# Attention and two expert layers on one core: one small fetch reordered, one slot's finish moved back, two weight splits moved, and a copy shared by two engines

## The chip, the cores and the metric

The kernel runs on one core of one Trainium2 chip. The metric is the device time of one execution in microseconds (us). One core has TensorE (PE in the rows; its weight loads are PEld), VectorE (DVE), ScalarE (ACT), GpSimd (POOL) and SyncE (SP), which here only starts transfers. Each engine works through its own instructions in order, and the engines meet at semaphores.

## The reference, cut to what matters

Sizes: 4 batches, 8 heads, 576 tokens a batch, head size 64, model width 512, hidden width 2048.

```python
scores = q @ k^T / 8, causal;  a = softmax(scores);  local = a @ v
phi(x) = (x if x > 0 else exp(x) - 1) + 1
mem_ret = phi(q) @ M_prev;  mem_norm = phi(q) . z_prev + 1e-6
g = sigmoid(beta) per head
x = g * mem_ret / mem_norm + (1 - g) * local          # 2304 tokens x 512
h = x @ w_in;  x = piecewise(h) @ w_out               # first expert layer
h = x @ w_in2; out = max(0.01 h, h) @ w_out2          # second expert layer
```

## The kernel before, in words

**Attention** is cut into 32 slots. A slot is one pair of heads and one part of the queries: slots 0 to 15 take queries 0 to 319 ("short", part 0), slots 16 to 31 queries 320 to 575 ("long", part 1). Slots 0 to 7 multiply in plain float32; later slots, and the experts, split every operand into a high and a low half (suffixes h and l: `WAh`/`WAl`, `WBh`/`WBl`, `Xh`/`Xl`, `Gh`/`Gl`, `PTh`/`PTl`) and multiply three or four times. The high half is a copy on ACT, the low half a subtraction on DVE or POOL.

A slot passes through three stages, so three slots are under way at once: `front` (memory product, scores, maxima, exponentials), `back` (transposes of the weights, product with v), `last` (scaling with the norms, and the split of x that the experts read). Its chain outside PE is this:

- `memory_out` (L743, ACT) copies the memory product from PSUM to `mem`, both heads at once.
- `cut_norms` (L384, L385, SP) fetches the norm rows out of `mem` into `rn` with two small transfers. `factors` (L1010 to L1017, DVE) waits for these and for the last exponential, adds, inverts, gates and transposes.
- `send_norms` and `send_sums` (L392, L398, SP) write the result to DRAM, and `spread_factors` (L408, SP, two transfers) reads it back over all partitions.
- `scale_memory` (L1212, POOL, two instructions) multiplies the memory part, and `finish` (L1218 and L1220, POOL) makes x. Slot 3 is finished on DVE (L1091, L1098). `split_slot` (L881 on ACT, L1121 on DVE) then makes the halves for the experts, and `store_tail` (L416, SP) stores the 64 columns that belong to another chunk.

**The experts** work on x in chunks of 256 tokens, eight units to a chunk: `hidden` (L670 to L672) and `output` (L694, L695, L700) on PE, `unit` on ACT and DVE between them, and `unit` on POOL (L1291) for `Gl`. Chunk 0 needs slots 0 to 3 finished. The first six slots (`OPENING`) run by themselves. From slot 6 on each engine walks over a common tick g, eight ticks to a slot (k = g % 8), and every function call stands at a tick written by hand. Units begin at `G0 = 50`, one for four ticks. So PE's order of slots and units is fixed: unit 7's second half of `hidden` stands at g = 75, slot 9, k = 3.

The tables `FIRST_AT` and `SECOND_AT` place the splits of the remaining weight tiles at ticks. For a tile of `w_in`, ACT makes `WAh` (L868) and POOL `WAl` (L1286) at that tick. `hidden` of unit U, half a, waits for tile 2U + a of `WAl`.

Some buffers share memory, so their names in the rows differ: `PTh_raw` is the plain transposed weights, `PTl_raw` is `mem`, `bc` or `xt` of every second or third early slot, and `Rh_raw` and `xraw` are second input buffers.

In the long slots PE computes the memory product (L581), then the outer half of the scores (L534), then waits until `mem` is copied out, since the inner half of the scores goes into the same two PSUM banks:

```python
for outer in (True, False):
    if not outer:
        pe.wait_ge(mem_out, n + 1)
```

Of the kernel before, what the change touches and what calls it, by code (L numbers as in the profile page):

```python
# [13 lines left out]
PAIRS = HEADS // 2  # L14
# [99 lines left out]
OPENING = 6  # L114
# [2 lines left out]
OTHER_BANKS = 6  # L117


FIRST_AT = {51: 6, 52: 7, 59: 8, 60: 9, 61: 10, 62: 11, 67: 12, 68: 13, 69: 14, 70: 15}  # L120
SECOND_AT = {53: (4,), 54: (5,), 55: (6, 7), 61: (8,), 62: (9,), 63: (10, 11), 69: (12,), 70: (13,), 71: (14, 15)}
SECOND_LOW_AT = {48: (2, 3), 55: (4,), 57: (5, 6), 58: (7,), 63: (8,), 65: (9, 10), 66: (11,), 71: (12,), 73: (13, 14), 74: (15,)}

# [44 lines left out]
def build(nc, short, long, v_short, v_long, beta, wa1, wb1, wa2, wb2, out):  # L168
# [6 lines left out]
    with ExitStack() as ctx:  # L175
# [12 lines left out]
        def sem(name):  # L188
            return ctx.enter_context(nc.semaphore(name))
# [39 lines left out]
        q_lo, k_lo, f_lo, v_lo = (sem(x) for x in ("q_lo", "k_lo", "f_lo", "v_lo"))  # L229
        q_min, phi_exp, phi_done = sem("q_min"), sem("phi_exp"), sem("phi_done")  # L230
        s_done, max_done, p_exp = sem("s_done"), sem("max_done"), sem("p_exp")
        mem_done, mem_out, mem_scaled = sem("mem_done"), sem("mem_out"), sem("mem_scaled")
        n_cut, rn_sum, rn_inv, rn_gated, norms_sent, sums_sent, factors_in = (sem(x) for x in ("n_cut", "rn_sum", "rn_inv", "rn_gated", "norms_sent", "sums_sent", "factors_in"))
        rt_out = sem("rt_out")
        t_done, pt_hi, pt_lo = sem("t_done"), sem("pt_hi"), sem("pt_lo")
# [11 lines left out]
        def after(eng, counter, value):  # L247
            if value > 0:
                eng.wait_ge(counter, value)
# [107 lines left out]
        def _(sp):  # L357
# [21 lines left out]
            def cut_norms(n):  # L379

                w = QL[part(n)] // D
                sp.wait_ge(mem_out, n + 1)
                after(sp, rn_sum, n)
                sp.dma_start(rn[0:D, 6:6 + w], mem_place(n)[D:D + 1, 0, 0:w * D].rearrange("o (p i) -> o p i", p=D)).then_inc(n_cut, 16)  # L384
                sp.dma_start(rn[0:D, 11:11 + w], mem_place(n)[0:1, 1, 0:w * D].rearrange("o (p i) -> o p i", p=D)).then_inc(n_cut, 16)  # L385
# [37 lines left out]
            def slot(n, k):  # L423
                front, back, last = stage(n)
                if k == 0 and front is not None and OPENING + 2 <= front + 1 < SLOTS:
                    load_qkm(front + 1)
                if k == 2 and last is not None:
                    store_tail(last)
                if k == 3 and front is not None:
                    cut_norms(front)  # L430
                if k == 4 and back is not None and part(back) == 1:
                    load_tail(back)
                if k == 5 and back is not None:
                    spread_factors(back)
                if k == 6 and front is not None and front > OPENING:
                    load_v(front)
                if k == 7 and front is not None:
                    send_norms(front)
                    send_sums(front)

            def opening(n):
                front, back, last = stage(n)
                cut_norms(front)
                if n < OPENING - 2:
                    load_qkm(front + 2)
                if back is not None:
                    spread_factors(back)
                if n >= OPENING - 2:
                    load_qkm(front + 2)
                load_v(front + 1)  # L450
                send_norms(front)
                send_sums(front)
                if last is not None:
                    store_tail(last)
# [70 lines left out]
        def _(pe):  # L525
# [12 lines left out]
            def scores(n):  # L538
                if n < PLAIN:
                    pe.wait_ge(qkm_in[odd(n)], loads(n))  # L540
                    if n == 0:
                        pe.wait_ge(first_keys, 16)
                else:
                    pe.wait_ge(q_lo, split_before(n + 1))
                    pe.wait_ge(k_lo, split_before(n + 1))
                if n < OTHER_BANKS:
                    after(pe, max_done, tiles_before(n))
                else:
                    pe.wait_ge(x_sum, values_before(n - 1))
                    pe.wait_ge(pt_lo, low_before(n - 1))  # L550
                    pe.wait_ge(mem_out, n)
                    last = memory(n)
                if part(n) == 0:

                    for q0, width, col, _, _ in reversed(TILES[0]):
                        tile = both_heads(n, q0, (0, 0), width, (col // BANK, col // BANK), col % BANK)
                        if n >= OTHER_BANKS and col == BANK:
                            tile.then_inc(mem_done, 1)
                else:

                    last.then_inc(mem_done, 1)
                    for outer in (True, False):
                        if not outer:
                            pe.wait_ge(mem_out, n + 1)
                        for q0, width, col, _, _ in TILES[1]:
                            banks = (0, 1) if outer else (1, 0)
                            tile = both_heads(n, q0, [bank * width // 2 for bank in banks], width // 2, banks, col)
                tile.then_inc(s_done, 1)
# [151 lines left out]
        def _(sc):  # L720
# [18 lines left out]
            def memory_out(n):  # L739
                ql = QL[part(n)]  # L740
                sc.wait_ge(mem_done, n + 1)
                after(sc, mem_scaled, 2 * (n - 2 if n < PLAIN else n - 1))
                sc.activation(mem_place(n)[:, :, 0:ql], memory_bank(n), ACT.Copy).then_inc(mem_out, 1)  # L743

            def plain_weights(b):
                sc.wait_ge(t_done, turned_before(b) + 1)
# [39 lines left out]
            def slot(n, k):  # L786
                front, back, last = stage(n)
                coming = n + 1 if n + 1 < SLOTS else None
                if front is not None and k == 0:
                    memory_out(front)  # L790
                if front is not None and k == 1:
                    exps(front, 0)
                if k == 3 and last is not None:
                    split_slot(last)
                if k == 2 and front is not None:
                    exps(front, 1)
                split_next = coming is not None and coming >= PLAIN
                if k == 2 and split_next:
                    q_high(coming)
                if k == 3 and back is not None and back < PLAIN:  # L800
                    plain_weights(back)
                if k in (3, 4) and back is not None and back >= PLAIN:
                    weights_high(back, k - 3)
                if k == 0 and back is not None and back >= PLAIN:
                    v_high(back)
                if k == 4 and coming is not None:
                    phi_exponent(coming)
                if k == 4 and split_next:
                    k_high(coming)
                if k == 6 and back is not None and back >= PLAIN:  # L810
                    values_part(back)
                if k == 6 and split_next:
                    f_high(coming)
# [146 lines left out]
        def _(ve):  # L960
            def row_max(n, h):
                ve.wait_ge(s_done, n + 1)
                after(ve, t_done, turned_before(n - 1))
                for i, (_, width, _, at, _) in enumerate(TILES[part(n)]):
# [3 lines left out]
                    if i == 0 or beside_memory:  # L968
# [2 lines left out]
                    ve.tensor_tensor_reduce(as_score(n, prob[:, n % 2, h, at:at + width]), score_tile(n, h, i), as_score(n, mask[:, S - width:S]),  # L971
                                            -SCALE if n < PLAIN else -1.0, LIMIT, ALU.add, ALU.min, negmax[:, h, i:i + 1]).then_inc(max_done, 1)

            def plain_weights(b):
                ve.wait_ge(t_done, turned_before(b) + 2)
                after(ve, pv_done, values_before(b))
                ve.tensor_copy(PT[:, 1, 0:2 * PLAIN_COLS].rearrange("p (a c) -> p a c", a=2), At[:, 0:2, PLAIN_FROM:PLAIN_FROM + PLAIN_COLS]).then_inc(pt_lo, 1)
# [60 lines left out]
            def slot(n, k):  # L1038
                front, back, last = stage(n)
                coming = n + 1 if n + 1 < SLOTS else None  # L1040
                if front is not None and k == 0:
                    row_max(front, 0)
                    row_max(front, 1)
                if k == 1 and coming is not None:
                    least_q(coming)
                if k == 3 and last is not None:
                    split_slot(last)
                if k == 4 and back is not None and back < PLAIN:
                    plain_weights(back)
# [140 lines left out]
        def _(gp):  # L1190
# [14 lines left out]
            def scale_memory(n):  # L1205

                ql = QL[part(n)]
                gp.wait_ge(factors_in, 32 * n + 32)
                gp.wait_ge(mem_out, n + 1)
                for h in range(2):  # L1210
                    r = slice(D * h, D * h + D)
                    gp.tensor_tensor(bc_place(n)[r, 1, 0:ql], mem_place(n)[r, h, 0:ql], bc_place(n)[r, 1, 0:ql], ALU.mult).then_inc(mem_scaled, 1)  # L1212
                    gp.wait_ge(mem_scaled, 2 * n + h + 1)
# [8 lines left out]
            def slot(n, k):  # L1222
                front, back, last = stage(n)
                coming = n + 1 if n + 1 < SLOTS else None
                if k == 0 and last is not None:
                    if n == OPENING:
                        gp.wait_ge(wa_lo, 6)
                        scale_memory(last)
                    finish(last)
                if k == 0 and back is not None and back >= PLAIN:  # L1230
# [126 lines left out]
```

## Time and profile before

| | |
|---|---|
| median of 3 runs | 1013.73 us (1013.31 to 1013.98) |
| the profiled execution: its own time | 1014.41 us |
| its span, first to last instruction | 1012.6 us |
| mean granted TensorE clock | 0.998 of full |
| busy in the span | PE 992.1 us, ACT 517.0, DVE 445.2, POOL 429.8 |

The span is what the rows show. The execution's own time is 1.81 us longer than the span, and lies 0.68 us over the median of the runs.

### The profile page before, as it was taken

The page shows a single profiled execution, that of the slowest core. Times are in us where ns is not written, and L with a number is a line of the kernel's source. Part 1 is how long each engine was busy: PE and PEld are TensorE (multiplying, and loading weights), DVE is VectorE, ACT ScalarE, POOL GpSimd, SP SyncE. Part 2 cuts the span into 40 slices and gives each one's busy share as a digit, 9 for nine tenths or more (in the row PEclk, how much of TensorE's full clock was granted, in tenths as well). Part 3 has the DMA queues.
Part 4 walks back from the last instruction along what each step waited for, and adds up shares of the span by engine and source line. Part 5 has one row for each costly group of instructions (what it writes and reads, how often), then busy time and mean ns, then how long its engine had stood idle before and what let it go on. Part 6 is the DMA issues. An engine that isn't in the chain of part 4 may idle for free.

```text
span 1012.6 us, 16553 instructions
## 1 busy us (share of the span) xinstructions
PE 992.1 (98%) x6174; PEld 868.1 (86%) x6174; DVE 445.2 (44%) x1094; ACT 517.0 (51%) x1111; POOL 429.8 (42%) x382
## 2 busy tenths in 40 slices
PE   7989999999999999999999999999999999999998
PEld 4679899988999999999999998888888888888897
DVE  5768776756666666566421256112122121211111
ACT  5777677676767767676633365223222222322221
POOL 3567655656455454645432277222222222222222
PEclk9999999999999999999999999999999999999999
DMA  7664233333333333323101254000100200100010
GB/s 205 172 182 123 57 81 71 70 76 66 86 71 70 84 76 76 68 67 92 38 16 53 76 196 145 21 1 21 42 21 1 63 21 0 49 15 1 1 42 21
DMA packets 100112, 66.77 MB, mean 66 GB/s; under 512 B 76096, under 2 KB 89664, under 8 KB 100032
## 3 DMA queue, kind: packets, MB, share of 16 engines
q1 hardware_dynamic: 98720, 61.26, 23.8%
q10 hardware_dynamic: 1312, 4.46, 1.4%
q8 instruction: 49, 0.80, 0.3%
q14 instruction: 31, 0.25, 0.1%
HBM read 54.53 MB, written 11.08 MB: 65 GB/s over the span
## 4 chain that ended last, share of the span: by engine, by line
PE 86%; POOL 1%; ACT 1%; DVE 1%; issue 0%; POOLq 0%; ACTq 0%
PE Hp L672 12%; PE Hp L671 12%; PE Hp L670 12%; PE Yp L694 7%; PE Yp L695 6%; PE Yp L700 6%; PE At L700 6%; PE At L694 6%; PE At L695 6%; PE At L596 4%; PE At L621 4%; PE At L534 3%; PE At L581 1%; POOL bc L1212 0%; DVE WBl L1116 0%
## 5 line engine op out<-in xcount | busy, mean ns | idle before, releaser
L1291 POOL TENSOR_TENSOR Gl<-Gl_raw,Gh 128x512 fp32r<-128x512 f32 x144 | 191.3, 1329 | 435.5 <-ACT Gh L911 435.5
L670 PE MATMUL Hp<-Xh,WAh 128*128 128x256 f32 (+1 forms) x704 | 214.7, 305 | 0.2 <-DVE Xl L1121 0.2
L671 PE MATMUL Hp<-Xl,WAh 128*128 128x256 f32 (+1 forms) x704 | 212.6, 302 | 0.0
L672 PE MATMUL Hp<-Xh,WAl 128*128 128x256 f32 (+1 forms) x704 | 212.6, 302 | 0.0
L1137 DVE TENSOR_TENSOR Gl_raw<-Hp,Gl_raw 128x512 f32<-128x512 f32 x72 | 49.8, 692 | 297.4 <-ACT Gl_raw L903 297.4
L903 ACT ACTIVATE Gl_raw<-Hp 128x512 f32<-128x512 f32 x72 | 43.1, 598 | 230.5 <-PE Hp L672 230.5
L670 PEld LDWEIGHTS Hp<-Xh,WAh 128*128 128x128 f32 x704 | 134.0, 190 | 8.5 <-issue 0.4
L671 PEld LDWEIGHTS Hp<-Xl,WAh 128*128 128x128 f32 x704 | 134.2, 191 | 7.8
L911 ACT ACTIVATE Gh<-Gl_raw 128x512 fp32r<-128x512 f32 x144 | 90.9, 631 | 94.3 <-DVE Gl_raw L1137 52.3
L672 PEld LDWEIGHTS Hp<-Xh,WAl 128*128 128x128 f32 x704 | 134.0, 190 | 5.0
L694 PE MATMUL Yp<-WBh,Gh 128*128 128x512 f32 x320 | 132.5, 414 | 0.0
L695 PE MATMUL Yp<-WBl,Gh 128*128 128x512 f32 x320 | 125.7, 393 | 0.0
L695 PE MATMUL At<-WBl,Gh 128*128 128x512 f32 x256 | 99.6, 389 | 0.0
L694 PE MATMUL At<-WBh,Gh 128*128 128x512 f32 x256 | 99.6, 389 | 0.0
L727 ACT ACTIVATE prob<-prob,negmax 128x320 f32<-128x320 f32 (+2 forms) x160 | 87.7, 550 | 6.3 <-DVE negmax L971 6.3
L1139 DVE SCALAR_TENSOR_TENSOR Gl_raw<-Gl_raw,Hp 128x512 f32<-128x512 f32 x72 | 49.4, 686 | 93.5 <-ACT Gl_raw L907 93.2
L700 PE MATMUL Yp<-WBh,Gl 128*128 128x512 f32 x320 | 85.7, 390 | 0.0
L1193 POOL TENSOR_TENSOR Rl<-raw,Rh 128x704 fp32r<-128x704 f32 (+1 forms) x24 | 36.6, 1525 | 84.0 <-ACT Rh L768 84.0
L905 ACT ACTIVATE Gl_raw<-Hp,half 128x512 f32<-128x512 f32 x72 | 49.2, 683 | 44.2 <-PE Hp L672 44.2
L694 PEld LDWEIGHTS Yp<-WBh,Gh 128*128 128x128 f32 x320 | 60.3, 189 | 13.0 <-issue 2.0
L700 PEld LDWEIGHTS Yp<-WBh,Gl 128*128 128x128 f32 x320 | 60.1, 188 | 12.9
L695 PEld LDWEIGHTS Yp<-WBl,Gh 128*128 128x128 f32 x320 | 60.4, 189 | 9.4
(143 smaller groups left out, 1928.0 us busy)
## 6 DMA issues: line engine op xcount, KB each, us to landing
raw<-long SPq DMA_DIRECT2D x16, 480.0 KB, 4.3
WAl_raw<-w_in SPq DMA_DIRECT2D x12, 512.0 KB, 4.7
WBl_raw<-w_out SPq DMA_DIRECT2D x12, 512.0 KB, 3.8
Vs_raw<-v_long SPq DMA_DIRECT2D x16, 320.0 KB, 3.4
yT_scratch<-xraw SPq DMA_DIRECT2D x36, 128.0 KB, 2.5
prob<-yT_scratch SPq DMA_DIRECT2D x9, 512.0 KB, 4.6
out<-prob SPq DMA_DIRECT2D x34, 128.0 KB, 2.2
raw<-short SPq DMA_DIRECT2D x11, 384.0 KB, 4.4
```

The lines of the kernel that those rows point to most:

```text
L670: pe.matmul(h, WAh[:, f, j, :], xh, start=(j == 0), stop=False)
L671: pe.matmul(h, WAh[:, f, j, :], xl, start=False, stop=False)
L672: last = pe.matmul(h, WAl[:, f, j, :], xh, start=False, stop=(j == DT - 1))
L694: pe.matmul(y, gh, WBh[:, f, :], start=first, stop=False)
L695: pe.matmul(y, gh, WBl[:, f, :], start=False, stop=False)
L700: last = pe.matmul(y, gl, WBh[:, f, :], start=False, stop=(f == FT - 1))
L727: sc.activation(p, p, ACT.Exp, scale=-1.0, bias=negmax[:, h, i:i + 1], accum_out=rn[:, col[h]:col[h] + 1]).then_inc(p_exp, 1)
L905: sc.activation(a, h, ACT.Relu, scale=0.5, bias=half[:, :]).then_inc(relu_done, 1)
L911: sc.activation(Gh[:, U % 2, :], act[:, U % 2, :], ACT.Copy).then_inc(g_hi, 1)
L1137: ve.tensor_tensor(a, h, a, ALU.max).then_inc(g_done, 1)
L1139: ve.scalar_tensor_tensor(a, a, 1.0, h, ALU.min, ALU.max).then_inc(g_done, 1)
L1291: gp.tensor_tensor(Gl[:, U % 2, :], act[:, U % 2, :], Gh[:, U % 2, :].bitcast(F32), ALU.subtract).then_inc(g_lo, 1)
```

## The change

Four edits.

1. **Opening.** On SP, slot 1's `cut_norms` is issued in slot 0's round, ahead of slot 0's `send_norms` and `send_sums`.
2. **Slot 6.** The finish of slot 4's x (`scale_memory` and `finish` on POOL) moves from k = 0 to k = 3, behind unit 0's `Gl`, and waits on `g_lo` in place of `wa_lo`. Its `split_slot` on ACT and DVE moves from k = 3 to k = 6, and its `store_tail` on SP from k = 2 to k = 5. "The fifth x" is this one.
3. **Weights.** The splits of `w_in` tiles 14 and 15 move from ticks 69 and 70 (slot 8, k = 5 and 6) to 71 and 72 (slot 8, k = 7, and slot 9, k = 0).
4. **Long slots.** `memory_out` on ACT copies head 1 only. A new `memory_left` on DVE copies head 0, with its own semaphore `mem_left`, for which PE, SP and POOL wait as well as for `mem_out`.

```diff
-FIRST_AT = {51: 6, 52: 7, 59: 8, 60: 9, 61: 10, 62: 11, 67: 12, 68: 13, 69: 14, 70: 15}
+FIRST_AT = {51: 6, 52: 7, 59: 8, 60: 9, 61: 10, 62: 11, 67: 12, 68: 13, 71: 14, 72: 15}
...
                 sp.wait_ge(mem_out, n + 1)
+                after(sp, mem_left, n - PAIRS + 1)
...
-                if k == 2 and last is not None:
+                if k == (5 if n == OPENING else 2) and last is not None:
                     store_tail(last)
...
             def opening(n):
-                cut_norms(front)
+                if n != 1:
+                    cut_norms(front)
...
                 load_v(front + 1)
+                if n == 0:
+                    cut_norms(1)
                 send_norms(front)
...
                         if not outer:
+                            pe.wait_ge(mem_left, n - PAIRS + 1)
                             pe.wait_ge(mem_out, n + 1)
...
-                sc.activation(mem_place(n)[:, :, 0:ql], memory_bank(n), ACT.Copy).then_inc(mem_out, 1)
+                h = slice(part(n), 2)
+                sc.activation(mem_place(n)[:, h, 0:ql], memory_bank(n)[:, h, :], ACT.Copy).then_inc(mem_out, 1)
...
-                if k == 3 and last is not None:
+                if k == (6 if n == OPENING else 3) and last is not None:
                     split_slot(last)
...
+            def memory_left(n):
+                ve.wait_ge(mem_done, n + 1)
+                ve.wait_ge(mem_scaled, 2 * (n - 1))
+                ve.tensor_copy(mem_place(n)[:, 0, 0:QL[1]], memory_bank(n)[:, 0, :]).then_inc(mem_left, 1)
...
                 if front is not None and k == 0:
+                    if part(front) == 1:
+                        memory_left(front)
                     row_max(front, 0)
...
                 gp.wait_ge(mem_out, n + 1)
+                after(gp, mem_left, n - PAIRS + 1)
...
-                if k == 0 and last is not None:
+                if k == (3 if n == OPENING else 0) and last is not None:
                     if n == OPENING:
-                        gp.wait_ge(wa_lo, 6)
+                        gp.wait_ge(g_lo, 1)
                         scale_memory(last)
                     finish(last)
```

How the order of instructions moves, first on SP in the opening, from the load of slot 2's rows to the load of slot 2's v (`rn<-mem` are the norms, `rn_scratch` the sends, `bc<-rn_scratch` slot 0's factors). Before:

```order
L372 DMA raw<-short 128x768
L377 DMA xraw<-v_short 128x6x64
L392 DMA rn_scratch<-rnr 64x2x5
L398 DMA rn_scratch<-rt 4x32x32
L384 DMA rn<-mem 64x1x5
L385 DMA rn<-mem 64x1x5
L372 DMA Rh_raw<-short 128x768
L408 DMA bc<-rn_scratch 64x2x320 x2
L377 DMA Vs_raw<-v_short 128x6x64
```

The same place on SP after the change:

```order
L372 DMA raw<-short 128x768
L377 DMA xraw<-v_short 128x6x64
L385 DMA rn<-mem 64x1x5
L386 DMA rn<-mem 64x1x5
L393 DMA rn_scratch<-rnr 64x2x5
L399 DMA rn_scratch<-rt 4x32x32
L372 DMA Rh_raw<-short 128x768
L409 DMA bc<-rn_scratch 64x2x320 x2
L377 DMA Vs_raw<-v_short 128x6x64
```

The two fetches of slot 1's norms have passed the two sends of slot 0; nothing else there changes places.

POOL in slots 5 and 6, from the split of a weight tile pair (128x1024) on. Before:

```order
L1281 TENSOR_TENSOR WAl<-WAl_raw,WAh 128x1024
L1212 TENSOR_TENSOR bc<-mem,bc 64x320 x2
L1218 TENSOR_TENSOR xt<-xt,bc 128x320
L1220 TENSOR_TENSOR xt<-xt,bc 128x320
L1291 TENSOR_TENSOR Gl<-Gl_raw,Gh 128x512
L1286 TENSOR_TENSOR WAl<-WAl_raw,WAh 128x512 x2
```

And after:

```order
L1297 TENSOR_TENSOR WAl<-WAl_raw,WAh 128x1024
L1307 TENSOR_TENSOR Gl<-Gl_raw,Gh 128x512
L1227 TENSOR_TENSOR bc<-mem,bc 64x320 x2
L1233 TENSOR_TENSOR xt<-xt,bc 128x320
L1235 TENSOR_TENSOR xt<-xt,bc 128x320
L1302 TENSOR_TENSOR WAl<-WAl_raw,WAh 128x512 x2
```

`Gl` of unit 0 has passed the finish of slot 4, which still stands ahead of tiles 6 and 7.

POOL in slots 8 and 9, from tile 13 of `WAl` on. Before, with tile 14 in the "x2" row behind 13, and 15 after `Fl`:

```order
L1286 TENSOR_TENSOR WAl<-WAl_raw,WAh 128x512 x2
L1291 TENSOR_TENSOR Gl<-Gl_raw,Gh 128x512
L1198 TENSOR_TENSOR Fl<-phi,Fh 128x320
L1286 TENSOR_TENSOR WAl<-WAl_raw,WAh 128x512
L1212 TENSOR_TENSOR PTl_raw<-mem,PTl_raw 64x320 x2
L1218 TENSOR_TENSOR PTl_raw<-PTl_raw 128x320
L1220 TENSOR_TENSOR PTl_raw<-PTl_raw 128x320
L1203 TENSOR_TENSOR Vs<-Vs_raw,Vs 128x6x64
```

And after:

```order
L1302 TENSOR_TENSOR WAl<-WAl_raw,WAh 128x512
L1307 TENSOR_TENSOR Gl<-Gl_raw,Gh 128x512
L1212 TENSOR_TENSOR Fl<-phi,Fh 128x320
L1227 TENSOR_TENSOR PTl_raw<-mem,PTl_raw 64x320 x2
L1302 TENSOR_TENSOR WAl<-WAl_raw,WAh 128x512
L1233 TENSOR_TENSOR PTl_raw<-PTl_raw 128x320
L1235 TENSOR_TENSOR PTl_raw<-PTl_raw 128x320
L1217 TENSOR_TENSOR Vs<-Vs_raw,Vs 128x6x64
L1302 TENSOR_TENSOR WAl<-WAl_raw,WAh 128x512
```

`Gl`, `Fl` and the scaling move up, tile 14 stands behind the scaling, and tile 15 is the last of the stretch instead of the third from the middle.

## Rows read from the trace of the kernel before

**Rows 1.** The page, part 1: busy us, share of the span, instructions

```profile
PE 992.1 (98%) x6174; PEld 868.1 (86%) x6174; DVE 445.2 (44%) x1094; ACT 517.0 (51%) x1111; POOL 429.8 (42%) x382
```

**Rows 2.** Waits of PE, whole span: us in total, times, longest

```profile
PE At L609 <- DVE PTh_raw L977: 5.7, 4, 2.6
PE At L609 <- ACT PTh_raw L748: 2.3, 1, 2.3
PE At L534 <- ACT mem L743: 1.4, 2, 0.7
PE At L621 <- DVE PTh L995: 0.9, 2, 0.8
```

**Rows 3.** Timeline of the opening: start, duration, instruction, [idle before <- releaser]

```profile
11.43 0.69 ACT L743 ACTIVATE mem<-At 128x640 f32<-128x640 f32 x1
...
12.62 0.18 DVE L1010 TENSOR_TENSOR rnr<-rn,rn_tiny 128x16 f32<-128x16 f32 x1 [2.76 <-DMA rn<-mem]
...
15.45 1.50 SPq L385 DMA_DIRECT2D rn<-mem  x1
...
17.83 0.19 ACT L727 ACTIVATION_READ_ACCUMULATOR prob<-prob,negmax 128x1 f32 x1
...
20.55 0.94 DVE L1010 TENSOR_TENSOR rnr<-rn,rn_tiny 128x16 f32<-128x16 f32 x1 [2.71 <-DMA rn<-mem]
...
24.72 1.30 PE L609 MATMUL At<-PTh_raw,xraw 128*128 128x320 f32 x6 [2.62 <-DVE PTh_raw L977]
```

**Rows 4.** Windows: PE, PEld, DVE, ACT, POOL busy, clock, DMA share, GB/s

```profile
26.00:29.40 3.40, 3.40 (x17) 2.19 (x16) 2.62 (x15) 2.17 (x7) 1.15 (x2) 0.51 0.55 173
```

**Rows 5.** Timeline behind slot 3's factors, and L392's landing times

```profile
36.81 0.58 SPq L398 DMA_DIRECT2D rn_scratch<-rt  x1
...
39.35 1.26 SPq L408 DMA_DIRECT2D PTl_raw<-rn_scratch  x2
...
44.44 1.92 POOL L1212 TENSOR_TENSOR PTl_raw<-mem,PTl_raw 64x320 f32<-64x320 f32 x2 [1.66 <-issue]
...
47.92 0.39 PE L670 MATMUL Hp<-Xh,WAh 128*128 128x256 f32 x1 [0.19 <-DVE Xl L1121]
...
DMA to landing us min/median/max: 2.5/3.9/6.2
```

**Rows 6.** Timeline of slot 6, POOL, ACT and PE

```profile
55.67 2.65 POOL L1212 TENSOR_TENSOR bc<-mem,bc 64x320 f32<-64x320 f32 x2 [0.99 <-POOL WAl L1281]
...
60.23 0.42 ACT L881 ACTIVATE Xh<-xt 128x256 fp32r<-128x256 f32 x1 [2.55 <-POOL xt L1220]
...
61.39 2.41 PE L609 MATMUL At<-PTh_raw,xraw 128*128 128x320 f32 x12 [2.34 <-ACT PTh_raw L748]
```

**Rows 7.** Timeline of slots 8 and 9, POOL and PE

```profile
97.73 2.80 POOL L1286 TENSOR_TENSOR WAl<-WAl_raw,WAh 128x512 fp32r<-128x512 f32 x2 [0.21 <-ACT WAh L868]
...
101.98 0.85 POOL L1198 TENSOR_TENSOR Fl<-phi,Fh 128x320 fp32r<-128x320 f32 x1
...
108.18 1.03 POOL L1203 TENSOR_TENSOR Vs<-Vs_raw,Vs 128x384 fp32r<-128x384 f32 x1
...
102.98 0.42 PE L581 MATMUL At<-Fh,Rh 64*128 64x320 f32 x2 [1.41 <-POOL Fl L1198]
...
109.60 0.36 PE L670 MATMUL Hp<-Xh,WAh 128*128 128x256 f32 x1
```

**Rows 8.** Timeline of a long slot's memory copy, ACT and PE

```profile
339.44 0.60 ACT L743 ACTIVATE mem<-At 128x512 f32<-128x512 f32 x1 [2.83 <-PE At L581]
...
339.85 0.28 PE L534 MATMUL At<-Rh,Rl 64*128 64x224 f32 x2
340.09 0.40 PE L534 MATMUL At<-Rh 64*128 64x288 f32 x2
```

**Rows 9.** Lines L983 and L1026, 0 to 110 us: ns min/median/max, first and last start

```profile
L983 DVE COPY xt<-At x4: 477/485/492, 17.4 to 82.6; 128x320 f32<-128x320 f32 x4
...
L1026 DVE TENSOR_SCALAR phi<-Rh_raw x4: 322/901/1009, 7.9 to 57.5; 128x320 f32<-128x320 f32 x4
```

More of the change, by code:

```diff
@@ L231, in build @@
         s_done, max_done, p_exp = sem("s_done"), sem("max_done"), sem("p_exp")
-        mem_done, mem_out, mem_scaled = sem("mem_done"), sem("mem_out"), sem("mem_scaled")
+        mem_done, mem_out, mem_left, mem_scaled = sem("mem_done"), sem("mem_out"), sem("mem_left"), sem("mem_scaled")
         n_cut, rn_sum, rn_inv, rn_gated, norms_sent, sums_sent, factors_in = (sem(x) for x in ("n_cut", "rn_sum", "rn_inv", "rn_gated", "norms_sent", "sums_sent", "factors_in"))
@@ L1045, in slot @@
                     least_q(coming)
-                if k == 3 and last is not None:
+                if k == (6 if n == OPENING else 3) and last is not None:
                     split_slot(last)
```

## The prediction

> **What bounds the kernel now.** I read the page first: PE is busy 992.1 us of 1012.6 [rows 1]. So only what lets PE start sooner, or takes a hole out of its stream, counts, and all that the other engines save elsewhere is worth nothing. Next the waits of PE: few, and the large ones lie in the first 115 us. They are the product with v waiting for transposed weights (5.7 us, one of 2.6, and another of 2.3), the scores behind the memory copy (1.4 us in two long slots) and one of 0.8 us [rows 2]. Then the timelines around those waits, to see what the releaser itself waited for. After slot 10 the only waits of PE that the list has left are the two long-slot ones, so a microsecond won earlier is kept to the end. All sums are made against the profiled execution (1014.41 us) and brought to the median by 0.68 us at the end.
>
> **Edit 1, the early fetch.** In slot 1 DVE stood 2.71 us until 20.55, waiting for the norms [rows 3]. Their second fetch was issued at 15.45 and took SP till 16.95, since both stood behind slot 0's sends. Yet `mem` was copied at 11.43 + 0.69 = 12.12, and the buffer `rn` was free when slot 0's L1010 ended, 12.62 + 0.18 = 12.80 [rows 3]. Moved up, the second fetch is issued near 13.5. It used 20.55 - 15.45 = 5.1 us to land, so it is there by 18.6 at the worst. DVE's other condition is the last exponential, read out by 17.83 + 0.19 = 18.02 [rows 3]. So L1010 starts near 18.05 to 18.6, 2.0 to 2.5 us earlier, and the transposed weights for which PE waited 2.62 us until 24.72 are there when PE wants them. Behind that wait the granted clock was 0.51 from 26.0 to 29.4 [rows 4]: the lower level of 1.2 GHz, where 3.4 us of stream does what 1.7 us does at 2.4 GHz. If the hole is gone, I expect no fall, and 1.7 us more.
>
> Not all of that reaches the experts. PE's first `hidden` at 47.92 waits for slot 3's x, which waits for slot 3's factors: sums sent at 36.81, factors fetched at 39.35, scaling from 44.44 [rows 5]. Everything behind the landing moves with it. What is queued behind the moved fetch is every later issue of SP: slot 0's sends go 0.7 us later (two issues of about 0.6 us each in front, minus the idle that they fill), its factors too, and each later round's sends stand behind a fetch of factors that waits for the round trip of the sends before. That trip lasts 2.5 to 6.2 us whatever the engines do [rows 5]; here it was at most 39.35 - 36.81 = 2.54. Bounds: at best the full 2.0 + 1.7 = 3.7 us, at worst only that the last trip slips to the median 3.9 us from 2.54 and eats 1.4 of 2.1, leaving 0.7. I take 2.0, the gain of slot 1 alone, with the clock's share lost to SP's order.
>
> **Edit 2, slot 6.** ACT waited 2.55 us for POOL to finish slot 4's x, and behind this split stood the copy for which PE waited 2.34 us, until 61.39 [rows 6]. With the split at k = 6 the copy starts as soon as the exponentials are out (ACT's idle begins at 60.23 - 2.55 = 57.68) and ends near 58.4, before PE comes to it at 61.39 - 2.34 = 59.05. The 2.34 us go. What is late next: POOL now does unit 0's `Gl` first. Scaling took 2.65 us from 55.67 [rows 6]; it starts about 2 us later, so x of slot 4 is done near 62, where ACT and DVE reach their moved splits near 62.7. They are covered. The store of the tail waits in SP's queue ahead of slot 5's factor fetch and the next weight load; x is about 1.5 us later, but the store also no longer stands in front of slot 6's norms. I count 2.3. Bounds: 1.4, if SP's queue takes the difference back in slot 7, and 2.34.
>
> **Edit 3, weights.** At 102.98 PE had waited 1.41 us for `Fl`, which POOL began at 101.98; ahead of it stood tile 14, half of a row of 2.80 us, so 1.4 us [rows 7]. With the tile moved, `Fl` is 1.4 us earlier: gain 1.4. But POOL works from 97.73 to 108.18 + 1.03 = 109.21 with hardly a gap, and the same pieces stand there after the change in another order, with tile 15 last [rows 7]. So tile 15 is ready at 109.2 of the old clock, and the half of `hidden` that reads it, at 109.60 before, wants to start at 109.60 - 1.4 = 108.2. PE waits 1.0 for it. Net 0.4. (Bounds: 0.3 if POOL has new gaps of 0.1, 1.4 if PE has been delayed elsewhere or POOL is quicker without contention.) The scaling also comes earlier, so ACT's next `mem` copy and DVE's maxima do, by more than the 0.8 us for which PE waited on L995 [rows 2]: 0.8 more, or nothing if DVE's weight splits still end last.
>
> **Edit 4, long slots.** A typical long slot: the copy runs from 339.44 for 0.60, to 340.04, and PE's inner scores start at 340.09, where the pair before began at 339.85 [rows 8]. Elsewhere pairs of this stretch follow each other in 0.11 to 0.13 us, and the first pair after this stop takes 0.11 longer, so a stop costs 0.24 at most. A copy of 128x256 is not in the trace. ACT takes 0.69 for 640 columns and 0.60 for 512 [rows 3, 8], 0.09 for 128 columns, so 0.42 for 256. DVE copies 320 columns from PSUM in 0.485 [rows 9], and 64 fewer at one a cycle take 0.07 off: 0.42. Both ends near 339.87, PE near 339.92, 0.17 earlier. Sixteen slots, in two of which (the 1.4 us of [rows 2]) the copy starts late but is as much shorter: 16 x 0.17 = 2.7. Bounds: 16 x 0.24 = 3.8; and 0, if DVE's half ends at 340.04.
>
> The Trainium skill (VectorE: DVE Perf Modes, section "The TRN2 errata") gives a PSUM source as 120 cycles plus the columns at 0.96 GHz for VectorE and 172 plus the columns at 1.2 GHz for ScalarE. That is 0.39 and 0.36 us for 256 columns as an estimate, and the sum of this edit would be about 3.2 by it instead of 2.7. The 512-column row, 0.60 where it gives 0.57, agrees to 0.03.
>
> **The sum.** 2.0 + 2.3 + 0.4 + 0.8 + 2.7 = 8.2. 1014.41 - 8.2 = 1006.2, on the median's scale 1005.5.
>
> **Rivals.**
>
> A. *The stall moves to slot 5.* With slots 1 to 4 earlier and slot 3's factors held by the round trip, PE idles longer before slot 4's second half, and the clock falls there as it did at 26.0. For it: after 2.62 us of idling the clock fell [rows 3, 4]. Against: the hole I find there is about 2.2 us, and no fall followed the 2.34 us at 61.39 (that stretch ran its 12 matmuls in 2.41) [rows 6]. Price 1.7: 1007.2. Chance 0.24.
>
> B. *DVE's half does nothing* because DVE comes to it late or starts slower than ACT. Edit 4 is worth 0: 1008.2. Chance 0.08.
>
> C. *POOL holds DVE's half back; slower.* While POOL works, DVE's L1026 takes 0.90 to 1.01 us instead of 0.32 [rows 9], 0.6 more, and POOL scales and finishes at just this place. If the new copy were held so, it would end 0.43 later than ACT's whole copy did, 16 x 0.43 = 6.9 lost where 5.5 are won elsewhere: 1.4 slower, 1015.1. It decides from a hold that costs 0.34 us a slot (5.5 / 16). Against: L983, a copy from PSUM, stays within 477 to 492 ns from 17.4 to 82.6 us, POOL busy or not [rows 9]. By the Trainium skill (SBUF — State Buffer, section "SBUF: two separate sides") the pair shared with GpSimd is locked by a VectorE operation in a 2-port mode or with two SBUF inputs. A copy from PSUM is neither, and the rows agree. Chance 0.04.
>
> D. *The opening gives nothing and slot 6 is taken back in slot 7* by POOL or SP: edits 3 and 4 remain with 1.4: 1014.41 - 5.3, on the median's scale 1008.4. Chance 0.10.
>
> E. *All goes to the better bound* in the opening and in slots 8 and 9 (3.7, 2.34, 1.4, 0.8, and 3.2): 11.4, so 1002.3. Chance 0.08.
>
> **How the numbers follow.** The forecast, 1003.7 to 1007, has 0.46. With E, A, B and D the range 1001.9 to 1009.3 holds a little over 0.8 (each case spreads by one or two microseconds); its low end is the sum of the upper bounds (12.0 would be 1001.7), its high end B and D with half a microsecond lost. What a measurement of this kernel tells from no change is 0.2%, 2 us. Faster by more: 0.91 (all but C and the far end of D). Within 0.2%: 0.05. Slower by more: 0.04.
>
> **What would show it.** Edit 1: no wait of DVE's second L1010 for `rn`, no wait of 2.6 us at L609, clock 1.00 from 22 to 30, first `hidden` near 46. Edit 2: no idle of ACT before slot 4's `Xh`, none of PE before slot 5's product with v. Edit 3: `Fl` no longer in PE's waits, and a new wait of about 1 us of `hidden` for `WAl`. Edit 4: gap 340.09 - 339.85 = 0.24 shrinks to about 0.15, and long slots shorter by 0.17 each. I am wrong if the first `hidden` is not earlier, if a clock fall shows elsewhere in the opening, or if the slot period stays.

## The result, and the profile after

| | before | after |
|---|---|---|
| median of 9 runs, us | 1013.98 (1012.38 to 1014.88) | 1010.88 (1009.34 to 1013.09) |
| profiled execution, us | 1014.41 | 1010.12 |
| its span, us | 1012.6 | 1008.2 |
| granted clock over the span | 0.998 | 1.000 |

The ratio is 0.9973, 95% interval [0.9963, 0.9983]: 2.7 us faster (1.7 to 3.8). The forecast was 8.2, and its range ended at 1009.3. The direction was right and the size was not.

The page of after, part 1, answers to [rows 1]:

```profile
PE 988.6 (98%) x6174; PEld 867.2 (86%) x6174; DVE 449.2 (45%) x1110; ACT 513.5 (51%) x1111; POOL 429.2 (43%) x382
```

The waits of PE in after (engine, line, releaser: us in total, times, longest) answer to [rows 2]. The lines of the listing have moved: L609 is now L614, L596 is L601, L534 is L538, L621 is L626, L670 is L675, L694 is L699:

```profile
PE At L614 <- DVE PTh_raw L989: 5.6, 5, 2.0
PE At L601 <- ACT mem L750: 2.2, 2, 1.4
...
PE Hp L675 <- DVE Xl L1135: 1.1, 1, 1.1
PE At L538 <- DVE mem L984: 1.1, 2, 0.6
...
PE At L626 <- DVE PTh L1007: 0.8, 2, 0.7
PE Hp L675 <- POOL WAl L1302: 0.6, 1, 0.6
PE Yp L699 <- DVE WBl L1130: 0.6, 1, 0.6
PE At L586 <- POOL Fl L1212: 0.2, 1, 0.2
```

The two waits that the change aimed at (2.6 in slot 1, 2.3 in slot 6) are gone, and four have come or grown: 1.4 before the turning (PE's transposes of the weights) of slot 3, 1.1 for `Xl`, and the 0.6 for `WAl` and for `WBl`. The total on DVE's `PTh_raw` hardly moved (5.7 to 5.6), though its longest wait is gone.

To see where the time went I compare the start of each slot's first memory product on PE. A slot's length is the distance to the next.

| | before | after | forecast |
|---|---|---|---|
| start of slot 6's memory | 51.38 | 49.83 | about 2 earlier |
| slot 6 | 16.66 | 14.04 | 2.3 shorter |
| slot 7 | 16.77 | 18.97 | same |
| slots 8 and 9 | 35.31 | 34.97 | 1.2 shorter |
| a long slot | 17.74 | 17.62 | 0.17 shorter |

**The opening of after** (start, duration, instruction, idle before and its releaser) answers to [rows 3, 5]:

```profile
13.34 0.47 SPq L385 DMA_DIRECT2D rn<-mem  x1
13.86 0.60 SPq L386 DMA_DIRECT2D rn<-mem  x1
14.50 0.64 SPq L393 DMA_DIRECT2D rn_scratch<-rnr  x1
...
18.52 0.18 DVE L1022 TENSOR_TENSOR rnr<-rn,rn_tiny 128x16 f32<-128x16 f32 x1 [0.20 <-ACT prob L732]
...
24.98 1.79 POOL L1227 TENSOR_TENSOR bc<-mem,bc 64x320 f32<-64x320 f32 x2 [3.03 <-issue]
...
26.86 0.70 ACT L750 ACTIVATE mem<-At 128x640 f32<-128x640 f32 x1 [1.65 <-POOL bc L1227]
27.71 0.85 PE L601 MATMUL At<-ident,prob 128*128 128x128 f32 x6 [1.42 <-ACT mem L750]
...
46.76 0.39 PE L675 MATMUL Hp<-Xh,WAh 128*128 128x256 f32 x1 [1.12 <-DVE Xl L1135]
```

The norms of slot 1 are in time: DVE adds them at 18.52, where it stood until 20.55 before. But slot 0's sends start at 14.50 instead of 13.31, its factors are used at 24.98 instead of 23.43, and slot 3's `mem` (which shares slot 0's buffer) waits for them, and PE behind it. Of the 1.19 by which the sends are later, 0.47 is not the change's: slot 0's own sum of norms starts at 13.09 here and at 12.62 before. From that sum to the first send it is 1.41 here and 0.69 before, so the fetch ahead of the sends costs 0.72. The first `hidden` starts 1.16 earlier, not 2.

**Slots 6 and 7 of after**, SP, DVE and PE, answer to [rows 6]:

```profile
57.34 2.28 PE L614 MATMUL At<-PTh_raw,xraw 128*128 128x320 f32 x12
...
66.43 0.38 SPq L372 DMA_DIRECT2D raw<-short  x1
...
72.93 0.33 DVE L1038 TENSOR_SCALAR phi<-raw 128x320 f32<-128x320 f32 x1 [4.74 <-DMA raw<-short]
...
73.91 0.50 PE L699 MATMUL Yp<-WBh,Gh 128*128 128x512 f32 x1 [0.56 <-DVE WBl L1130]
...
77.27 1.30 PE L614 MATMUL At<-PTh_raw,Vs_raw 128*128 128x320 f32 x6 [1.13 <-DVE PTh_raw L989]
```

The product with v of slot 5 starts with no wait. A slot later DVE stands 4.74 us for the rows of slot 8. They were issued at 66.43, behind the sends of slot 6's norms, and took 6.5 us. Queued behind that instruction on DVE are the `WBl` splits and the copy of the transposed weights, and PE waits for both.

**Slots 8 and 9 of after**, PE, answer to [rows 7]:

```profile
99.85 0.41 PE L586 MATMUL At<-Fh,Rh 64*128 64x320 f32 x2 [0.21 <-POOL Fl L1212]
...
107.36 0.39 PE L675 MATMUL Hp<-Xh,WAh 128*128 128x256 f32 x1 [0.64 <-POOL WAl L1302]
...
111.79 0.39 PE L626 MATMUL At<-PTh,Vs 128*128 128x320 f32 x1 [0.68 <-DVE PTh L1007]
```

**A long slot of after**, ACT, DVE and PE, answers to [rows 8]:

```profile
336.19 0.39 ACT L750 ACTIVATE mem<-At 128x256 f32<-128x256 f32 x1 [2.83 <-PE At L586]
336.19 0.42 DVE L984 COPY mem<-At 128x256 f32<-128x256 f32 x1 [0.92 <-PE At L586]
...
336.60 0.28 PE L538 MATMUL At<-Rh,Rl 64*128 64x224 f32 x2
336.72 0.40 PE L538 MATMUL At<-Rh 64*128 64x288 f32 x2
```

The outer half's last pair starts at 336.60 and the inner half's first at 336.72. That is the 0.12 at which pairs of this width follow each other anyway: the stop is closed.

### The profile page after: what moved, and what is told of

The parts are those of the page before. It is cut to its first block, busy times and chain, and to the rows that moved or that the text cites. A ratio compares the mean times of both kernels' runs of the same rounds, so it can differ in the third digit from the quotient of the medians.

```text
span 1008.2 us, 16616 instructions
## 1 busy us (share of the span) xinstructions
PE 988.6 (98%) x6174; PEld 867.2 (86%) x6174; DVE 449.2 (45%) x1110; ACT 513.5 (51%) x1111; POOL 429.2 (43%) x382
## 4 chain that ended last, share of the span: by engine, by line
PE 87%; DVE 4%; DMA 3%; ACT 2%; SPq 2%; issue 2%; POOL 1%; DVEq 0%; POOLq 0%; ACTq 0%
PE Hp L677 12%; PE Hp L676 12%; PE Hp L675 12%; PE Yp L699 7%; PE Yp L700 7%; PE Yp L705 6%; PE At L705 6%; PE At L699 6%; PE At L700 6%; PE At L601 4%; PE At L626 4%; PE At L538 3%; PE At L586 1%; DMA raw<-short 1%; DMA rn<-PTl_raw 1%
## 5 line engine op out<-in xcount | busy, mean ns | idle before, releaser
L675 PE MATMUL Hp<-Xh,WAh 128*128 128x256 f32 (+1 forms) x704 | 214.7, 305 | 1.8 <-DVE Xl L1135 1.1
L675 PEld LDWEIGHTS Hp<-Xh,WAh 128*128 128x128 f32 x704 | 134.0, 190 | 10.3 <-DVE Xl L1135 1.3
L699 PE MATMUL Yp<-WBh,Gh 128*128 128x512 f32 x320 | 132.6, 415 | 0.6 <-DVE WBl L1130 0.6
L699 PE MATMUL At<-WBh,Gh 128*128 128x512 f32 x256 | 99.6, 389 | 0.0
L699 PEld LDWEIGHTS Yp<-WBh,Gh 128*128 128x128 f32 x320 | 60.3, 189 | 13.9 <-issue 2.0
```

The costliest lines, as they stand in the source:

```text
L675: pe.matmul(h, WAh[:, f, j, :], xh, start=(j == 0), stop=False)
L699: pe.matmul(y, gh, WBh[:, f, :], start=first, stop=False)
```

## The experiments

All twelve were timed against the kernel before on the same chip, in three sets. A ratio of 0.9990 is 1 us.

### First set: each part of the change alone

The edits are the four parts of the diff, each put alone into the kernel before.

> The kernel before with the first part of the change alone: slot 1's norms are cut in opening slot 0, behind the load of the values and ahead of slot 0's two sends. The forecast priced this part at 2.0 us off. The trace of the changed kernel shows less in its place: the values' wait of slot 1 (2.62) is gone, but slot 0's factors are used 1.55 later on GpSimd (24.98 against 23.43) and a new wait of 1.42 stands at slot 3's turning, so that the first hidden matmul starts 1.16 earlier and slot 6's memory 1.55 earlier. Theory 1 (slot 0's sends were pushed back behind the cut): 1.2 to 1.6 us off, ratio 0.9984 to 0.9988, with a wait of 1 us or more at the turning of slot 3. Theory 2 (the opening gained the full 2.0 and the other parts cost it): ratio 0.9980 and no such wait.

Measured: **1.0006 [0.9997, 1.0014]**. Theory 2 is out, and so is Theory 1: there is no gain. Slot 6's memory starts at 50.13, 1.25 before the profile of before, as Theory 1 had it, but this profile of before was not typical (below). Theory 1's wait of 1 us or more at the turning of slot 3 is not there: PE does not stand for `mem` in this profile but for 0.4 at 12.8.

> The kernel before with the second part alone (x's finish, split and tail store of slot 6 moved behind the weights and values). The forecast priced it at 2.3 us off and kept. Theory 1, from the trace of the changed kernel: slot 6 gives 2.3 or more, and slot 7 takes about 2 of it back, because the rows of slot 8 are issued behind slot 6's sends and land only some 6 us later, while VectorE has them ahead of its copies and splits: ratio 0.9993 to 1.0000, with a wait of 2 us or more of VectorE's least_q on the load of slot 8's rows and waits of TensorE in slot 7. Theory 2 (kept, as forecast): ratio 0.9975 to 0.9979, and slot 8's memory starts 2.3 us earlier than before's 84.81.

Measured: **1.0001 [0.9991, 1.0011]**. Slot 6 takes 14.03 and slot 7 18.67, and DVE waits for slot 8's rows:

```profile
71.67 0.33 DVE L1026 TENSOR_SCALAR phi<-raw 128x320 f32<-128x320 f32 x1 [4.42 <-DMA raw<-short]
```

Theory 1 holds in its mechanism: the part gives 2.3 in slot 6 and loses most of it in slot 7.

> The kernel before with the two moved entries of the table of weight splits alone. The forecast gave it 0.4 us off net, and 0.8 more for the wait of the values of slot 9 on PTh. In the changed kernel Fl's wait of 1.41 fell to 0.21, a wait of 0.64 of a hidden matmul on the low part of a weight tile is new, and the wait on PTh is still there with 0.83 in two. Theory 1: 0.3 to 0.6 us off, ratio 0.9994 to 0.9997. Theory 2 (the wait of 1.41 was not set by the moved splits; the rest of the change removed it): ratio 1.0000 or above, with Fl's wait still above 1 us.

Measured: **0.9994 [0.9985, 1.0003]**, with slots 8 and 9 together at 34.94. This fits Theory 1 and is too small for the interval to settle.

> The kernel before with the memory's copy shared by ScalarE and VectorE in the sixteen long slots alone. The forecast gave 0.17 us a slot, 2.7 in all. In the changed kernel a long slot takes 17.616 us against 17.741, 0.125 less, and the sixteen long slots give 1.9. Theory 1 (VectorE's half, 0.42 us long, is what TensorE now waits for): 1.8 to 2.1 us off, ratio 0.9979 to 0.9982. Theory 2 (the halves give 0.17 as forecast and the other parts of the change took some of it): 2.7 off, ratio 0.9973. Theory 3 (nothing of it outlasts the noise of the granted clock late in the kernel): ratio above 0.9990.

Measured: **0.9985 [0.9974, 0.9997]**. Long slots take 17.59 to 17.63, and the sixteen give 1.9. Theory 1 has the number right by the trace, though not its reason: DVE's half is over before PE's next pair would start anyway (the long slot of after, above). The interval (0.3 to 2.6 us) holds the 1.9 and ends just short of Theory 2's 2.7.

**What this set showed beside its question.** Three of these kernels have the opening of before, instruction for instruction, and still differ there (starts in us):

| opening of before, unchanged | second sum of norms (DVE) | slot 6's memory |
|---|---|---|
| before | 20.55 | 51.38 |
| e4_memory_alone | 21.27 | 51.95 |
| e2_slot6_alone | 18.15 | 48.90 |
| e3_weights_alone | 17.94 | 48.48 |

So the stall of 2.71 that the first part removes was there in two executions of four. The rows of e3_weights_alone, SP and DVE, beside [rows 3]:

```profile
15.23 0.60 SPq L385 DMA_DIRECT2D rn<-mem  x1
...
17.94 0.18 DVE L1010 TENSOR_TENSOR rnr<-rn,rn_tiny 128x16 f32<-128x16 f32 x1 [0.20 <-ACT prob L727]
```

The same issue that took 1.50 took 0.60 here. The DMA view of the window 15 to 16 us names a packet of instructions (packets, MB, share of 16 engines), first in before, then in e3_weights_alone:

```profile
q14 instruction: 1, 0.01, 9.5%
```

```profile
q14 instruction: 1, 0.01, 3.1%
```

9.5% of 16 engines in 1 us is 1.52 us for this packet, and 3.1% is 0.50. The Trainium skill (Runtime: NRT & Kernel Launch, section "Instruction fetch mechanics") has each sequencer fetch its instructions through a DMA queue of its own, mostly hidden. That would fit a fetch that is usually hidden and here sometimes is not, while bulk loads fill the same engines. The view does not say whose instructions the packet holds.

### Second set: the rows of slot 8, the first part undone, SP's instructions moved

The earlier load of slot 8's rows is this edit of SP's `slot` (and k = 0 starts with slot 9's rows):

```diff
+                if k == 1 and n == OPENING:
+                    sp.wait_ge(s_done, n + 1)
+                    load_qkm(PLAIN)
```

> The changed kernel, with the load of slot 8's rows issued in slot 6 behind slot 6's scores (some 13 us earlier) in place of the start of slot 7. In the changed kernel slot 6 takes 14.04 us from its memory to slot 7's (before 16.66), and slot 7 takes 18.97 (before 16.77): 2.2 are given back, where VectorE waits 4.74 for these rows and holds its copies and splits behind. Theory 1 (slot 7's loss is the late landing of slot 8's rows): slot 7 takes 17.0 or less, VectorE has no such wait, and the kernel is 1.9 to 2.2 us faster than the changed one: ratio to before 0.9963 or less. Theory 2 (slot 7's loss is set by the other loads or by PE's weights, and the rows only arrive with them): slot 7 stays above 18.3 and the ratio at 0.9975 or above.

Measured: **0.9954 [0.9942, 0.9966]**, 4.7 us off against 2.7 for the change. The load is issued at 52.31 and slot 7 takes 16.76. DVE no longer waits for the rows:

```profile
68.16 0.76 DVE L1041 TENSOR_SCALAR phi<-raw 128x320 f32<-128x320 f32 x1
```

Theory 1: slot 7's loss was the late landing of slot 8's rows.

> The changed kernel with its first part undone: slot 1's norms are cut again behind slot 0's sends, the other three parts stay. The four profiles whose opening is that of before reach slot 6's memory at 48.48 and 48.90, or at 51.38 and 51.95, where the issue of the second piece of slot 1's norms is held (1.50 and 1.80 against 0.60); the two with the first part reach it at 49.83 and 50.13, without that hold. Theory 1 (the first part trades a sometimes lost 3 us for 1.2 always paid, and is worth nothing on average): within 0.1% of the changed kernel, ratio 0.9970 to 0.9982, and slot 6's memory at 48.5 to 49 or above 51. Theory 2 (the first part gives what was forecast, 2.0): 2 us slower than the changed kernel, ratio 0.9990 or above.

Measured: **0.9969 [0.9958, 0.9981]**, beside 0.9973 with the part. Theory 1 by the time: the part is worth nothing that these runs can show. Its picture of two openings does not hold: slot 6's memory starts at 49.76, between its "48.5 to 49" and its "above 51", with the sum of norms in time at 18.25.

> The kernel before with the earlier load of slot 8's rows alone. There VectorE waits 2.48 for these rows in slot 7, and TensorE does not stand for it (slot 7 takes 16.77). Theory 1 (the rows' landing is hidden as long as slot 6 keeps its wait of 2.34, and costs only once that is gone): 0 to 0.4 us off, ratio 0.9996 to 1.0000. Theory 2 (the rows' landing costs something in any case): 1 us or more off, ratio below 0.9990.

Measured: **0.9997 [0.9988, 1.0007]**. Theory 1.

The next one puts this ahead of SP's opening in the kernel before:

```diff
+            for _ in range(32):
+                sp.wait_ge(consts0, 2)
```

> The kernel before with 32 waits that are already met, on SyncE, ahead of the opening, where SyncE stands for some 4 us for the first memory anyway. In the profile of before a packet of instructions (q14) is under way at 15.3 for 1.5 us, and the issue of the second piece of slot 1's norms at 15.45 takes 1.50; in a profile with the same opening this packet takes 0.5 and the issue 0.60. Theory 1 (the norms are late when SyncE waits there for its own instructions, and more instructions ahead move that place): the packet comes at another time, the issue at 15 takes 0.6, VectorE's second sum of norms starts at 18.2 or before, and slot 6's memory at 49.0 or before; some 1 us faster on the median if nothing else is held. Theory 2 (the hold comes from other DMA traffic and not from instructions): the packet's time or the hold is as before, and the ratio is 1.0000.

Measured: **1.0007 [0.9997, 1.0017]**. The packet came in the window 16 to 17 at 1.9% (0.3 us), the issue took 0.6, and the sum of norms ran at 18.72. But the kernel was no faster, and slot 6's memory started at 51.02: PE's clock fell twice on the way (below). As most unchanged openings are not held either, this one trace proves nothing on the fetch. Two traces speak against it as the only cause. In e1_norms_alone SP's issue at 20.43 takes 1.71 with no packet of q14 under way, only one of another instruction queue (q8). In g1_best_no_e1 the issue takes 0.60, and DVE still stands 1.74 for the norms. That instructions hold the issue stays a reading of packets that coincide, not a shown cause.

### Third set: combinations

`g1` is f1 without the first part, `g3` is f1 without the third, `g4` is the kernel before with the second part and the early load. `g2` is f1 with, at the end of each slot n from 7 on,

```diff
                 if k == 7 and front is not None:
+                    if PLAIN < front + 2 < SLOTS:
+                        load_qkm(front + 2)
                     send_norms(front)
```

in place of the load at the next slot's start. This moves the loads of slots 9 to 31.

> The changed kernel with the earlier load of slot 8's rows and without the first part of the change. Theory 1 (the first part is worth nothing on average): within 0.1% of the version that has it, ratio to before 0.9945 to 0.9963, slot 6's memory at 48.5 to 49.8 where no clock fall lies in the opening. Theory 2 (the first part gives 2 us): ratio 0.9970 or above.

Measured: **0.9949 [0.9936, 0.9963]**, beside 0.9954 with the part. Theory 1 again. Slot 6's memory starts at 50.78, with a clock fall just ahead of it at 46.7.

> The changed kernel with the earlier load of slot 8's rows, and with the rows of slots 9 to 23 loaded at the end of the slot before the one in which they are now, ahead of the two sends of norms. With slot 8's rows early, TensorE still waits 0.8 for PTh in slot 9, where VectorE stands 1.59 for slot 10's rows and then runs three weight splits ahead of the transposed weights, and 0.6 for a low weight tile. Theory 1 (those waits come from the rows' landing): slots 8 and 9 together 0.8 to 1.4 shorter than 34.61, another 0.0008 to 0.0014 off the ratio of 0.9954. Theory 2 (the sends, now behind a load of 480 KB, bring the factors later and cost as much): ratio 0.9954 or above, with a wait for the factors in slots 8 to 10.

Measured: **0.9943 [0.9930, 0.9955]**. Slots 8 and 9 take 34.14, 0.47 less than in f1, where Theory 1 asked for 0.8 or more. The wait for `PTh` is gone, and the one for the low weight tile has grown to

```profile
106.14 0.38 PE L678 MATMUL Hp<-Xh,WAh 128*128 128x256 f32 x1 [1.00 <-POOL WAl L1305]
```

The waits for `PTh` came from the rows' landing, but half the gain went to the next in line. In time it can't be told from f1.

> The changed kernel with the earlier load of slot 8's rows and with the third part (two weight splits moved) undone. Slots 8 and 9 take 34.95 to 34.97 in the three profiles that have the moved splits, and 35.29 to 35.33 in five of before's order. Theory 1: 0.36 slower than the version that has it, slots 8 and 9 at 35.3, ratio 0.0004 higher. Theory 2 (with slot 7 shorter the splits come in time and the third part only brings its new wait): as fast or faster, slots 8 and 9 at 34.6 or less.

Measured: **0.9941 [0.9929, 0.9952]**, not slower than with the part. Its slots 8 and 9 take 34.98, between the two theories. The third part's 0.4 us is below what these runs can show.

> The kernel before with the second part (slot 6) and the earlier load of slot 8's rows, nothing else. Alone the second part measured 1.0001 and the load 0.9997. Theory 1 (two limits in a row: the wait in slot 6 and the rows of slot 8, either hides the other): together 2.2 to 2.8 us off, ratio 0.9972 to 0.9979, slots 6 and 7 together 30.8 where before takes 33.43. Theory 2 (they add up as measured alone): ratio 0.9993 or above.

Measured: **0.9966 [0.9954, 0.9978]**, against 1.0001 and 0.9997 for the two alone. Slots 6 and 7 take 30.78, as Theory 1 had it; its band of time lies at the far end of the interval, all but the last 0.0001 inside. PE's memory products of slots 6, 7 and 8:

```profile
49.35 0.81 PE L584 MATMUL At<-phi,raw 64*128 64x320 f32 x4
...
63.37 0.81 PE L584 MATMUL At<-phi,Rh_raw 64*128 64x320 f32 x4
...
80.13 0.41 PE L584 MATMUL At<-Fh,Rh 64*128 64x320 f32 x2
```

g1, g2 and g3 are the fastest kernels of this study, 5 to 6 us below before, and not told apart from each other or from f1.

## Why the prediction was wrong, step by step

The same stage of all fourteen profiles, with and without the part that bears on it:

| stage | without | with | difference |
|---|---|---|---|
| start of slot 6's memory (part 1) | 48.48 to 51.95, mean 50.26 (9) | 47.99 to 50.80, mean 49.73 (5) | -0.5 |
| slot 6 (part 2) | 14.87 to 17.89, mean 16.37 (6) | 14.02 to 14.04 (8) | -2.3 |
| slot 7 (part 2), slot 8's rows late | 16.77 to 17.40, mean 17.01 (5) | 18.18, 18.67, 18.97 | +1.6 |
| slot 7 (part 2), rows early | 16.78 (f4) | 16.75 to 16.76 (5) | 0.0 |
| slots 8 and 9 (part 3; without g2) | mean 35.16 (8) | mean 34.79 (5) | -0.4 |
| a long slot (part 4) | 17.74 (7) | 17.62 (7) | -0.12 |

**Edit 1, forecast 2.0, got nothing.** This is the step that failed most. The first half of its mechanism came as forecast: the two fetches are issued at 13.34 and 13.86, and in after DVE stops waiting. Even the delay of slot 0's sends is the 0.7 that the prediction gave: from slot 0's sum of norms to the first send it is 0.69 or 0.70 in all nine profiles without the part, and 1.41 or 1.42 in four of the five with it (2.00 in g2). Two other things failed.

First, the prediction took the stall as a property of the kernel, and it was one of the execution profiled. With the opening unchanged DVE stands over 1 us for slot 1's norms in 3 of 9 profiles (before 2.71, e4 2.81, g1 1.74), and PE then stands 2.6 in slot 1. Where the norms are in time the part has nothing to gain.

Second, "DVE's other condition is the last exponential" left one out. The program also lets this sum wait until slot 0's sends have landed, since they read the buffers that `factors` writes again, and the part makes these sends later. In g2, which has the part, they are what DVE stands for, and PE stands 2.62 in slot 1 all the same:

```profile
19.51 0.57 DVE L1025 TENSOR_TENSOR rnr<-rn,rn_tiny 128x16 f32<-128x16 f32 x1 [3.07 <-DMA rn_scratch<-rt]
...
23.32 0.90 PE L617 MATMUL At<-PTh_raw,xraw 128*128 128x320 f32 x1 [2.62 <-DVE PTh_raw L992]
```

The 1.42 at slot 3's turning in after is no fixed price of the part either: f3, without the part, has 1.24 there, and e1, with it, has none. The 1.1 for `Xl` is there in five profiles without the part, too. Six profiles have no clock fall on the way to slot 6. The four without the part start slot 6's memory at 48.48 to 49.76, the two with it at 47.99 and 49.83.

**The clock** was not in the sum of 2.0, but in the bound of 3.7 and in Rival A. The fall that the prediction hung on the hole of 2.62 us also comes in other places when that hole is away. One row of windows each (busy time of PE, PEld, DVE, ACT, POOL, then the granted clock, DMA share, GB/s), for after, e1_norms_alone and f1_load8_early, to set beside [rows 4]:

```profile
26.00:29.40 3.40, 1.98 (x15) 1.61 (x13) 3.28 (x15) 2.01 (x4) 2.49 (x3) 1.00 0.80 202
```

```profile
18.50:21.50 3.00, 3.00 (x16) 1.90 (x14) 1.86 (x11) 1.36 (x4) 1.50 (x1) 0.50 0.88 314
```

```profile
30.50:33.50 3.00, 3.00 (x16) 2.69 (x16) 2.12 (x5) 1.79 (x7) 2.77 (x3) 0.50 0.53 162
```

In the first 50 us six of the fourteen profiles show no fall, seven show one and p1_before_32waits shows two. (Later, e2 has one at 102 and p1 one at 62.) With the first part 3 of 5 have a fall, without it 5 of 9. So the clear clock of after can't be put down to the change. The hole is not without a link, though. PE stands 2.6 in slot 1 in four profiles (before, e4, g1, g2). In three of them the clock falls at 22.6 to 25.9, and in g1 at 46.7. None of the other ten has a fall that starts between 22 and 30.

**Edit 2, forecast 2.3 and kept.** With the part slot 6 takes 14.0 in all eight profiles. What it gains is again a draw: without it, four profiles take 15.89 to 16.66 (mean 16.35, so 2.3 on average), f4 (with the load moved) takes 14.87 just behind a clock fall, and p1's 17.89 holds a fall. The line "I count 2.3" failed in what is late next: I looked at POOL and at the store in SP's queue, and not at DVE's in-order wait for slot 8's rows. Their load stands behind slot 6's sends, and came 2.8 us earlier when PE came 4.2 earlier. Before, DVE already waited 2.48 for them, without PE standing: that wait was the cover, and it was in the trace to be read. f1 and g4, with the load moved, show it: slot 7 is back at 16.76, and g4 is 3.4 us off where the part alone gave nothing. The bound of 1.4 was too kind; by the stages 0.7 was left.

**Edit 3, forecast 0.4 net.** The rows agree: 0.4 as the mean, `Fl`'s wait down from 1.41 to 0.21, a new wait of 0.64 for `WAl` where I had 1.0. The 0.8 added for L995 failed: after still shows 0.68 and 0.15 there, because DVE's own `WBl` splits and its wait of 1.59 us for slot 10's rows end last. The prediction had named that as the other end, and took the wrong one.

**Edit 4, forecast 2.7, got 1.9.** The copies took 0.42 and 0.39 where I had 0.42 for both. These rows of after give ns min/median/max, for DVE's line and for ACT's:

```profile
L984 DVE COPY mem<-At x16: 423/423/425, 213.7 to 477.1; 128x256 f32<-128x256 f32 x16
...
L750 ACT ACTIVATE mem<-At x21: 383/386/707, 135.0 to 477.1; 128x256 f32<-128x256 f32 x16, 128x640 f32<-128x640 f32 x5
```

The Trainium skill's (VectorE: DVE Perf Modes, section "The TRN2 errata") estimates of 0.39 and 0.36 were each 0.03 short. The estimate from rows met DVE's copy and was 0.03 long for ACT's. What failed is the 0.17: I moved PE's start by what the copy was shortened. But PE's pairs follow each other in 0.12 at best, so a gap of 0.24 can give 0.12, and 16 x 0.12 is the 1.9 that the long slots gave. The bound of 3.8 also counted the 0.11 by which the first pair after the stop was longer, and that stayed: in after this pair still takes 0.40.

**Rivals.** D came closest, and had a chance of 0.10: the opening gives nothing and slot 7 takes slot 6 back. It blamed POOL or SP and not DVE's wait, and still gave edit 4 its 2.7. A's clock fall does wander, but about as often without the part as with it. B and C are out: DVE's half is never held, 423 to 425 ns in sixteen slots. The parts as measured, 0 + 0.7 + 0.4 + 0 + 1.9, make 3.0, and the ratio says 2.7 (1.7 to 3.8).

## What to carry to other kernels

A hole seen in one profile can be a draw. Before a gain is counted from it, look at how far the runs of that kernel lie apart (here 2.5 us in nine of them), or at the same stage in a second profile. When an instruction is moved ahead of others, read in the program every wait that hangs on those others, and not only the ones that the trace shows as last. When a stall goes, ask for every transfer that the next stage waits for: when was it issued, and what set that time? If its load doesn't move up with the engines, the stall goes there. And the gain of a closed gap ends at the pace at which the instructions follow each other without one.

## What the runs showed of the hardware

The granted clock of PE fell to its lower level (0.50 in the rows, 1.2 GHz) for 3 to 4 us, once for over 6, at 18, 22, 26, 30 or 46 us, or not at all, with the same work in the opening. A hole in PE's work was no sure sign of it. In g1_best_no_e1 PE stood 2.63 us until 23.71, and the clock fell only at 46.7. In e3_weights_alone PE worked 0.17 us of these two, and the clock did not fall in the whole opening:

```profile
14.00:16.00 2.00, 0.17 (x2) 0.09 (x1) 2.00 (x13) 1.38 (x6) 1.69 (x1) 1.00 0.55 194
```

Part of the scatter of the runs goes with it. Of 35 runs of the kernel before on one chip, the five with a mean clock of 1.000 had a mean of 1011.4 us, the seventeen with 0.998 1012.5, and the five with 0.996 or less 1014.6. What decides whether it falls in a given execution stays open.
